# Gated linear attention and two feed-forward parts: batches 2 and 3 work through each attention chunk in two halves of 64 tokens

### What does this kernel compute?

```python
# attention, for each batch and head; alpha lies in 0.8 to 1.0
for t in range(S):
    state = alpha[:, :, t, :, None] * state + np.einsum('bhd,bhe->bhde', k[:, :, t], v[:, :, t])
    y[:, :, t] = np.einsum('bhd,bhde->bhe', q[:, :, t], state)
...
gate = 1.0 / (1.0 + np.exp(-gate_pre))          # gate_pre: 5-tap causal convolution of y
x = (gate * (y @ w_val)) @ w_out
...
u = x + np.real(np.fft.fft(np.fft.fft(x, axis=1), axis=2))
un = (u - mu) / np.sqrt(var + 1e-06)
out = u + np.maximum(un @ w_ch1, 0.0) @ w_ch2
```

### What does the change do?

For batches 2 and 3 (HALVES_FROM = 2) a chunk is done as two halves of 64 tokens, with a middle state between them. Scores are formed only within a half, for all four combinations of half and head parity. Values and state lie under each other in one tile (keyed), scores and queries in another (asked), so that one matmul gives a half's whole y. ScalarE moves queries (dup) and states (mid, blk) to where these tiles need them. The key tiles are summed for each half, the last chunk's first half included. Sums and scores of chunk c + 1 stand ahead of y of chunk c. Products h take three banks in turn from batch 1's slots on, the loads of q, k, alpha and v for the late batches are issued by GpSimd, and the plans are shifted.

```diff
-KEYS_FROM, ROWS_FROM = 1, 1
+KEYS_FROM, HALVES_FROM, ROWS_FROM = 1, 2, 1
 
 
 def attention(b, c, *kinds):
     return [(kind, b, c, 0) for kind in kinds
-            if not (kind in ("sum", "state", "kt", "kx") and c == NCH - 1) and not (kind == "kx" and b < KEYS_FROM)]
+            if not (b < HALVES_FROM and kind in ("sum", "state", "kt", "kx") and c == NCH - 1) and not (kind == "blk" and c == 0)]
...
         sch += [("whi", 0, WN.index("w1"), 0)] + attention(n, 0, "load")
     if 0 < b < B - 1:
-        sch += attention(n, 1, "load", "inv", "scale")
-    sch += [("zsum", b, 0, 0), ("oddrow", b, 0, 0)]
+        sch += attention(n, 1, "load", "inv", "kmul")
+    sch.append(("zsum", b, 0, 0))
+    if 0 < b < B - 1:
+        sch += attention(n, 0, "sum")
+    sch.append(("oddrow", b, 0, 0))
+    if 0 < b < B - 1:
+        sch += attention(n, 0, "state", "mid") + attention(n, 1, "kx", "blk", "kt")
...
-LATER = {"pair": (0, 6), "stat": (2, 9), "scores": (None, 1, 6, 10, 14, 18), "y": (2, 6, 10, 14, 18, 21),
-         "load": (None, None, 3, 6, 10, 14, 22), "inv": (None, None, 4, 7, 11, 15, 24), "scale": (None, None, 5, 8, 12, 16, 26),
-         "kx": (None, 1, 5, 9, 13, None, 27), "ux": ((5, 7), (13, 15)),
-         "wlo": (), "x": (12, 24), "gate": (21, 36),
-         "taps": ((14, 14, 16, 16, 17, 17, 18, 18, 18, 19, 19, 20), (27, 28, 28, 29, 29, 30, 30, 31, 31, 32, 32, 33))}
+LATER = {"pair": (0, 8), "stat": (2, 12), "norm": (4, 16), "y": (4, 8, 12, 16, 19, 22), "scale": (),
+         "load": (None, None, None, 5, 9, 13, 23), "inv": (None, None, 1, 6, 10, 14, 24),
+         "kmul": (None, None, 3, 7, 11, 15, 26), "kx": (None, None, 3, 7, 11, 15, 27), 
+         "qmul": (None, None, 5, 9, 13, 17, 26), "dup": (None, 1, 6, 10, 14, 18, 27), "ux": ((6, 7), (18, 20)),
+         "clear": None, "wlo": (), "x": (14, 24), "gate": (23, 36),
...
+        if n >= HALVES_FROM:
+            for c, s in enumerate(plan["dup"][:NCH]):
+                if s is not None:
+                    slots[s] += attention(n, c, "dup")
+            for c, s in enumerate(plan["y"]):
+                if c + 1 < NCH:
+                    slots[s] += attention(n, c + 1, "sum", "scores")
+                slots[s] += attention(n, c, "y")
+                if c + 1 < NCH:
+                    slots[s] += attention(n, c + 1, "state", "mask")
+                    slots[s + 1] += attention(n, c + 1, "mid")
+                if c + 2 < NCH:
+                    slots[s] += attention(n, c + 2, "kt")
+                    slots[s + 1] += attention(n, c + 2, "blk")
     sch = []
     for g in range(NG):
         for f in range(NF):
             steps = slots[g * NF + f]
-            early = [st for st in steps if st[0] in ("sum", "y", "state", "scores")]
+            early = [st for st in steps if st[0] in ("y", "sum", "scores") or (st[0] == "state" and n < HALVES_FROM)]
...
-    return b == B - 1 or (b == 0 and g == 0 and f < 6)
+    return b == B - 1 or (b == 0 and g == 0 and f < 6) or HALVES_FROM <= b + 1
...
-            k = (0, 1, 4)[i % 3]
+            k = (0, 1, 4 if b == B - 1 or b == 0 else 5)[i % 3]
...
+        z6 = region(8 * NP * HC * 4 + 4 * NP * VW * 4)
+        asked = at("asked", [128, 2, 2, NP, 2, HC], F32, z6)
+        qd = at("qd", [128, 2, NP, CH], F32, z6)
+        scores = at("scores", [128, 2, NP, CH], F32, z6 + 2 * NP * CH * 4)
+        z7 = z6 + 4 * NP * CH * 4
+        keyed = at("keyed", [128, 2, 2, NP, VW], F32, z7)
...
+        by_head = evens_odds.rearrange("j e p t -> j e (p t)")[:, :, 0:NP * HC].rearrange("j e (p t) -> j e p t", p=NP)
+        key_sums = evens_odds.rearrange("j e p t -> j e (p t)")[:, :, NP * HC:NP * (HC + DH)].rearrange(
+            "d a (p v) -> d a p v", p=NP)
+        bank = [ctx.enter_context(nc.psum_tensor(f"bank{i}", [128, 512], F32)) for i in range(6)]
+        sums = bank[5].rearrange("d (p v) -> d p v", p=NP)
...
+            def load_rows(b, c, dst, src, used, loaded):
+                pool.wait_ge(used, b * NCH + c)
+                for rows in (slice(0, DH), slice(64, 64 + DH)):
+                    pool.dma_start(dst[rows], src[b, c, rows]).then_inc(loaded[c % 2], 16)
+
+            def load_values(b, c):
+                pool.wait_ge(s_y, b * NCH + c - 1)
+                for a in range(2):
+                    rows = slice(a * HC, (a + 1) * HC)
+                    pool.dma_start(keyed[rows, c % 2, a], v[b, c, rows]).then_inc(s_vin[c % 2], 16)
+
             for w in SCHEDULE:
                 kind, b, a, f = w
-                if kind == "out" and b < B - 1:
+                n = b * NCH + a
+                if kind in ("inv", "scale", "kmul", "qmul") and HALVES_FROM * NCH - 1 <= n < B * NCH - 1:
+                    nb, nc_ = divmod(n + 1, NCH)
+                    if kind == "inv":
+                        load_rows(nb, nc_, a_in, alpha, s_inv, s_decay)
+                    if kind in ("scale", "kmul"):
+                        load_rows(nb, nc_, k_in, k, s_kd, s_kin)
+                    if kind in ("scale", "qmul"):
+                        load_rows(nb, nc_, q_in, q, s_qd, s_qin)
+                elif kind == "y" and HALVES_FROM * NCH <= n < B * NCH - 2:
+                    load_values(*divmod(n + 2, NCH))
+                elif kind == "clear":
+                    pool.wait_ge(s_y, HALVES_FROM * NCH)
+                    pool.memset(keyed[:, :, :, :, :], 0.0).then_inc(s_clear, 1)
+                    pool.wait_ge(s_clear, 1)
+                    pool.memset(asked[32:64, :, 1, :, 0, :], 0.0).then_inc(s_clear, 1)
+                    pool.wait_ge(s_clear, 2)
+                    load_values(HALVES_FROM, 0)
+                    load_values(HALVES_FROM, 1)
...
+                elif kind == "dup":
+                    n = b * NCH + a
+                    act.wait_ge(s_clear, 2)
+                    act.wait_ge(s_qd, n + 1)
+                    moved = asked[:, n % 2]
+                    act.activation(moved[64:64 + DH, 0, :, 0, :], moved[0:DH, 0, :, 1, :], ACT.Copy).then_inc(s_dup, 1)
+                    act.activation(moved[0:DH, 1, :, 0, :], moved[64:64 + DH, 1, :, 1, :], ACT.Copy).then_inc(s_dup, 1)
+                elif kind == "mid":
+                    n = b * NCH + a
+                    act.wait_ge(s_mid, late(n) + 1)
+                    act.wait_ge(s_y, n - 1)
+                    for e in range(2):
+                        last = act.activation(keyed[0:DH, a % 2, 1, :, 64 * e:64 * e + DH], middle[64 * e:64 * e + DH, :, :],
+                                              ACT.Copy)
+                    last.then_inc(s_midc, 1)
+                elif kind == "blk":
+                    n = b * NCH + a
+                    act.wait_ge(s_st, updates(n - 1))
+                    act.wait_ge(s_y, n - 1)
+                    for e in range(2):
+                        last = act.activation(keyed[64:64 + DH, a % 2, 0, :, 64 * e:64 * e + DH],
+                                              carried[64 * e:64 * e + DH, :, :], ACT.Copy)
+                    last.then_inc(s_blk, 1)
...
+                        dve.wait_ge(s_dup, 2 * late(n) + 2)
+                        for half in range(2):
+                            rows = slice(half * HC, (half + 1) * HC)
+                            formed = by_head[rows] if half == 0 else by_head[rows, ::-1]
+                            last = dve.tensor_tensor(asked[rows, n % 2, half, :, :, :], formed.rearrange("j e p t -> j p e t"),
+                                                     mask[rows, rows].unsqueeze(1).unsqueeze(1).broadcast_to([HC, NP, 2, HC]),
+                                                     ALU.mult)
+                        last.then_inc(s_mask, 1)
+                        continue
...
+                elif kind == "state" and b >= HALVES_FROM:
+                    dve.wait_ge(s_sum, summed(n))
+                    dve.wait_ge(s_sc, n + 1)
+                    wait_for(dve, s_midc, late(n))
+                    dve.wait_ge(s_st, updates(n - 1))
+                    before = carried if c > 0 else starts[:, :, 1:1 + DH]
+                    dve.tensor_tensor(middle, key_sums[:, 0], before, ALU.add).then_inc(s_mid, 1)
+                    if c < NCH - 1:
+                        dve.wait_ge(s_mid, late(n) + 1)
+                        dve.wait_ge(s_blk, updates(n - 1))
+                        dve.tensor_tensor(carried, key_sums[:, 1], middle, ALU.add).then_inc(s_stn, 1)
+                        dve.wait_ge(s_stn, added(n))
+                        dve.wait_ge(s_fin, n + 1)
+                        dve.tensor_tensor(carried, carried, fin[:, c % 2, :].unsqueeze(2).broadcast_to([128, NP, DH]),
+                                          ALU.mult).then_inc(s_st, 1)
...
             def scores_of(b, c):
 
                 n = b * NCH + c
                 _, (_, kd_, qd_) = buffers(b, c)
                 wait_for(pe, s_mask, n)
+                if b >= HALVES_FROM:
+                    sums_read(n - 1)
+                    pe.wait_ge(s_kd, n + 1)
```

(93 more changed lines are left out.)

134 lines of the change are left out of this document (94 added, 40 removed).

### What did one profiled run look like?

How to read it: one execution, slowest core, us unless ns; L and a number is a source line. 1 busy time by engine, 2 the same in 40 slices (tenths; PEclk the granted TensorE clock), 3 DMA queues, 4 the chain that set the end, 5 groups by cost and what they waited for, 6 DMA issues and landing times.

```text
span 546.9 us, 13458 instructions
## 1 busy us (share of the span) xinstructions
PE 539.7 (99%) x5539; PEld 519.1 (95%) x5539; DVE 397.7 (73%) x874; ACT 207.3 (38%) x487; POOL 13.0 (2%) x29
## 2 busy tenths in 40 slices
PE   8999999999999999999999999999999999999997
PEld 7989999899999999999999999999999999999997
DVE  8998889989857786989767486998936484653322
ACT  5555554424352135325262134325334133422221
POOL 0010000000000000000000000000000000000000
DMA  8878111444212010455322001246300000022000
GB/s 267 245 271 302 44 44 55 125 153 129 71 53 75 31 44 24 135 138 172 96 62 68 29 1 45 85 139 189 90 1 30 28 2 1 1 59 78 13 28 30
DMA packets 36301, 47.21 MB, mean 86 GB/s; under 512 B 11632, under 2 KB 25200, under 8 KB 35984
## 3 DMA queue, kind: packets, MB, share of 16 engines
q1 hardware_dynamic: 34080, 40.97, 25.3%
q0 software_dynamic: 1728, 5.11, 2.7%
q10 hardware_dynamic: 432, 0.27, 0.2%
HBM read 35.32 MB, written 11.01 MB: 85 GB/s over the span
## 4 chain that ended last, share of the span: by engine, by line
PE 92%; DVE 5%; issue 1%; ACT 1%; DVEq 0%; POOL 0%; POOLq 0%
PE bank L1083 44%; PE bank L1172 27%; PE evens L1110 4%; PE bank L1157 4%; PE bank L1152 3%; PE bank L1240 2%; PE bank L1203 2%; PE sums L1134 2%; DVE w_lo L1006 1%; PE bank L1179 1%; PE bank L1274 1%; PE bank L1209 1%; PE bank L1284 1%; PE sums L1119 1%; DVE h_lo L1065 0%
## 5 line engine op out<-in xcount | busy, mean ns | idle before, releaser
L1065 DVE SCALAR_TENSOR_TENSOR h_lo<-bank,h_hi 128x256 fp32r<-128x256 f32 x144 | 60.1, 418 | 93.9 <-ACT h_hi L802 89.5
L1083 PE MATMUL bank<-unT_hi,w_hi 128*128 128x256 f32 x432 | 123.3, 285 | 0.9 <-DVE h_lo L1065 0.7
L1083 PE MATMUL bank<-unT_lo,w_hi 128*128 128x256 f32 x432 | 122.2, 283 | 0.0
L802 ACT ACTIVATE h_hi<-bank 128x256 fp32r<-128x256 f32 x144 | 55.0, 382 | 175.3 <-PE bank L1083 175.1
L1083 PE MATMUL bank<-unT_hi,w_lo 128*128 128x256 f32 x432 | 121.4, 281 | 0.0
L1172 PE MATMUL bank<-w_hi,h_hi 128*128 128x384 f32 x288 | 98.8, 343 | 0.0
L1172 PE MATMUL bank<-w_lo,h_hi 128*128 128x384 f32 x288 | 97.6, 339 | 0.0
L1172 PE MATMUL bank<-w_hi,h_lo 128*128 128x384 f32 x288 | 97.3, 338 | 0.0
L1083 PEld LDWEIGHTS bank<-unT_hi,w_hi 128*128 128x128 f32 x432 | 81.2, 188 | 3.3 <-DVE h_lo L1065 1.2
L1083 PEld LDWEIGHTS bank<-unT_hi,w_lo 128*128 128x128 f32 x432 | 81.6, 189 | 0.0
L1083 PEld LDWEIGHTS bank<-unT_lo,w_hi 128*128 128x128 f32 x432 | 81.4, 189 | 0.0
(11 more groups left out here) (187 smaller groups left out, 958.5 us busy)
## 6 DMA issues: line engine op xcount, KB each, us to landing
v_in<-in_v_dram SPq DMA_DIRECT2D x24, 224.0 KB, 3.0
w_raw<-in_w_dram SPq DMA_DIRECT2D x2, 2304.0 KB, 10.6
a_in<-in_alpha_dram SPq DMA_DIRECT2D x44, 96.9 KB, 2.3
q_in<-in_q_dram SPq DMA_DIRECT2D x44, 96.0 KB, 2.2
k_in<-in_k_dram SPq DMA_DIRECT2D x44, 96.0 KB, 2.3
turned_blocks<-turned SPq DMA_DIRECT2D x15, 256.0 KB, 2.3
kdT<-turned_blocks SPq DMA_DIRECT2D x60, 64.0 KB, 2.0
out_dram<-u POOLq DMA_DIRECT2D x18, 192.0 KB, 2.3
```

What stands on the lines that cost most here:

```text
L802: act.activation(h_hi[:, f % HBUF, :], ps[:, 0:GW], ACT.Relu).then_inc(s_hi, 1)
L1065: dve.scalar_tensor_tensor(h_lo[:, f % HBUF, :], ps[:, 0:GW], 0.0, h_hi[:, f % HBUF, :].bitcast(F32), ALU.max, ALU.subtract).then_inc(s_re ...
L1083: last = pe.matmul(ps, l, r, start=(i == 0), stop=(i == len(mms) - 1))
```

### What were the times without the change?

| What | Value |
|---|---|
| Time, median of 3 runs | 548.69 us (548.37 to 548.87) |
| Span of the profiled execution | 546.9 us |
| TensorE matmuls busy | 539.7 us (99%) |
| TensorE weight loads busy | 519.1 us (95%) |
| VectorE busy | 397.7 us (73%) |
| ScalarE busy | 207.3 us (38%) |
| GpSimd busy | 13.0 us (2%) |
| Chain that ended last | TensorE 92%, VectorE 5% |
| Granted TensorE clock, mean | 1.000 |

### What happened to the run time?

The edit hardly moved the run time (+0.41%).

The changed kernel took 551.21 us (549.13 to 553.14, 18 runs) against 548.65 us before (548.29 to 550.01, 18 runs): 1.0041 times as long, 95% interval 1.0032 to 1.0050. The forecast was 538 us. The profiled execution took 552.04 us with a span of 550.0 us, 3.1 us more than the span before.

A forecast was written before the change was run, and what follows sets the result against it. The prediction took TensorE to bound the kernel: 548.7 us, less 12.7 us of TensorE time removed, plus 2 us for new waits, gives 538 us, range 531 to 545 us.

The forecast's parts named there:

- TensorE bounds where the change acts, so its time is what counts: From 120 to 385 us TensorE is busy for all but 0.3 us, so the end moves by TensorE time removed.
- The halves take 12.7 us off TensorE: Attention of two batches: 1.25 us saved per middle chunk, 0.97 per last, 0.4 per first, 12.7 us in all.
- There is room; allow 2 us for new waits: Work added to ScalarE, VectorE (79% busy) and GpSimd fits; 2 us allowed as many copies sit ahead of h's.
- The third bank helps where TensorE waits for h_lo: Products h: a third bank helps where TensorE waited for h_lo; no separate size given.
- The strongest way to the slower side is short matmuls held by their instructions and weights, 558 us: Attention matmuls: scores stay 1.16 us, sums cost 1.16, y 2.25; 12 chunks add 9 us; chance of slower 0.07.
- the 21 ns of the estimate: Attention matmuls of 64 columns: estimated at 83 ns each, or 21 ns with four at once.

### Why was the prediction wrong?

Main cause of the measured outcome: the change sends the turned keys to DRAM in four issues of 128-byte pieces in place of one contiguous write (in lines of its diff that the excerpt above leaves out), so they come back too late. From the write to the first read it takes 5.8 us in place of 2.3 at the median, and TensorE stood 7.5 us in five waits ahead of the key sums, where it had stood 0.3. Behind three of them the clock fell to 1.2 GHz for 3.4 us each. That outweighed 9.1 us of real saving. With that write alone, put into the kernel before without any halves (there for batch 1 too), the kernel took 557.91 us in place of 548.6. With the key sum moved behind y and the same long trip, the changed kernel took 548.89 us; with the short trip and the same order it took 544.37 (the sums are then of other keys, in the same number and size). A repair that keeps the result, with a contiguous write, narrower weights that need no rearranged keys, and the sum behind y, took 546.81 us: then the halves win.

- "TensorE bounds where the change acts, so its time is what counts": right. It was busy 264.7 of 265 us there.
- "The halves take 12.7 us off TensorE": the right mechanism, the wrong size. It is 9.1 us, and the term that was mis-sized is the work before. Its middle chunk was priced at 3.8 us by busy time and takes 3.10 from the first start to the next product. Of the 0.7 us too much, 0.2 is a double count: the masked product's two shapes alternate, their rows of 20.2 and 9.7 us were added to 29.9, and together they are busy only 25.4 us. That is 2.3 us of saving over 12 chunks. The rest is that each group's time has the last matmul's way through the array in it, and four groups count it four times. The new groups were put at 2.56 us and take 2.12, an error of the same kind but smaller. With the masked product at 25.4 us the same working gives 10.4 us of saving.
- "There is room; allow 2 us for new waits": this step failed and decided the sign. It went through VectorE, ScalarE and GpSimd, and never through the path of the keys, although the change turns one write into four with a rearranged target. The waits for the keys rose from 0.3 to 7.5 us. The falls of the clock, of which the forecast had none, took 5.1 us in the profile (10.2 us at half speed), of which about 2 are net: with the long waits filled with useless matmuls no fall was left in the profile, and the kernel still took 551.26 us: the filling was 1.8 us longer than those waits, and the next waits grew by 3.2 us.
- "There is room" was wrong of VectorE as well: 79% was the mean of 265 us, while windows of 10 us in it stood at 97 to 98%, and the change adds 9.4 us of its work. In the change that matters less (with the decay scan of ten chunks cut to a quarter, 549.28 us in place of 551.21); once the keys come early it is the next bound (the same cut then brings 546.81 down to 544.59, and 544.37 to 542.10).
- "The third bank helps where TensorE waits for h_lo": right in direction and far larger than the 0.7 us of such waits in the profile before: without it the repaired version takes 549.68 us, some 2.8 us more by the ratios.
- "The strongest way to the slower side is short matmuls held by their instructions and weights, 558 us": it did not occur. 64-column matmuls started every 16.5 to 19 ns, near the 21 ns of the estimate. The slower side was reached by a way that the forecast did not name.

What stays open: whether the small pieces or the four issues make the trip long (one issue of the same pieces was slower still, 571.01 us, but it also had fewer pieces under way at once); how a lighter VectorE makes the change 1.9 us faster; and where in the trace all of the third bank's 2.8 us stand.

### What carries over to other kernels?

Price a group of pipelined matmuls from its first start to the next group's first start, not by its busy time, and never add the busy times of shapes that alternate: here the two errors made 3.6 of 12.7 us. When a change moves work closer together, follow each transfer that feeds it from producer to consumer with its new issue count and piece size: an engine at 100% has no slack to hide a trip that becomes 3.5 us longer. And read the room on a second engine in windows as short as the schedule's steps, not as a mean over a stage.

### What did the runs show of the hardware that was not expected?

- A write of 256 KB to DRAM let its reads start after 2.3 us at the median in contiguous rows (2.0 to 4.8 in the kernel before), after 5.8 us as four writes of 64 KB in 128-byte pieces (4.2 to 7.3), and after 8.7 us as one issue of the same pieces (8.0 to 12.7), with half as many of them under way at once.
- Idle stretches of TensorE of 1.84, 1.95 and 1.96 us were each followed, within 0.3 to 1.6 us of their end, by 3.4 us at 1.2 GHz. So was one of 1.59 us in the run with only the key sum moved behind y; one of 1.53 us in the change, one of 1.97 us in the run with filled waits and one of 1.99 us with the long trip in the kernel before were not. The length of the stretch alone did not decide it.
- An f32 matmul with 128x128 weights and only 64 columns took 114 ns an instruction, start to start, in a row of its like, no less than transposes with 128 columns (109 ns); matmuls on quarters of the array with 32- and 64-wide weights and 48 or 64 columns started every 11 to 19 ns.
- A VectorE addition or subtraction of 0.56 us took 1.62 us beside a GpSimd product, and 12 such products moved to GpSimd (8.2 us) cost VectorE 9.9 us in its other operations.
